# Block means of the second batch's values from high and low parts, at a later place, and fewer identity products at the start

### What is the reference?

```python
# q, k, v: (2, 8, 768, 64) float32; block = 32, window = 16
k_sum = k.reshape(B, H, nb, block, D).max(axis=3)
v_sum = v.reshape(B, H, nb, block, D).mean(axis=3)
scores_l = where(|i - j| < window, scale * q @ k.T, -1e9)
scores_s = scale * q @ k_sum.T + log(block)
a = softmax(concat([scores_l, scores_s]))
x = a @ concat([v, v_sum])                      # attention, 1536 rows of 512
x = (silu(x @ w_gate) * (x @ w_val)) @ w_out    # dense layer
out[mask_e] = gate_w * eom * (relu(x[mask_e] @ w1[e]) @ w2[e])   # for each expert e
```

### Which lines change?

Before the first scores 9 identity products are issued instead of 15, and the two runs of 3 after the first batch's means are gone. Those means are now made chunk by chunk in another bank, with the turn of the second query tile between the second and third chunk. The second batch's means move from before half step 7 to behind the query turn between half steps 10 and 11. For them ScalarE copies each chunk of the values to float32r (`high_v`), VectorE subtracts that from the values (`low_v`), and TensorE takes twelve float32r products instead of six float32 ones. The high parts lie where the raw keys were, so the copies wait for the last key turn.

```diff
-    TURN_ORDER = [("k", i) for i in range(TPB)] + [("q", 0), ("sum", 0), ("q", 1), ("q", 2), ("q", 3)]
+    TURN_ORDER = [("k", i) for i in range(TPB)] + [("q", 0), ("q", 1), ("sum", 0), ("q", 2), ("q", 3)]
...
+        vh = at("vh", X1, [P, CHUNKS, H, J, D], F32R)
+        vl = at("vl", X1 + 12 * KB, [P, CHUNKS, H, J, D], F32R)
...
-            return TURN_B
+            return PV_B if what == ("sum", 0) else TURN_B
... GpSimd
             low_w(2)
-            place_sums(1, 0, 2)
             low_w(3)
-            place_sums(1, 2, TPB)
+            place_sums(1, 0, TPB)
... TensorE
+            def sum_parts():
+                pe.wait_ge(mean_r, 1)
+                need(pe, turn_emptied, turn_before(("sum", 1)))
                 for c in range(CHUNKS):
+                    pe.wait_ge(v_split, c + 1)
                     lo = NBLK - BPC - c * BPC
                     for j in range(J):
+                        pe.matmul(ps[0:NBLK, TURN_B, :], blockmean_r[:, lo:lo + NBLK], vh[:, c, :, j, :],
+                                  start=(c == 0 and j == 0), stop=False)
+                        mm = pe.matmul(ps[0:NBLK, TURN_B, :], blockmean_r[:, lo:lo + NBLK], vl[:, c, :, j, :],
+                                       start=False, stop=(c == CHUNKS - 1 and j == J - 1))
                 mm.then_inc(turn_filled, 1)
...
-            keep_warm(PV_B, 15)
+            keep_warm(PV_B, 9)
             pe.wait_ge(built, 3)
             scores(0)
             scores(1)
             sum_values(0)
-            keep_warm(PV_B, 3)
+            sum_values(1)
             turn_q(1)
-            keep_warm(PV_B, 3)
+            sum_values(2)
...
             half_step(6)
-            sum_values(1)
             half_step(7)
...
                     turn_q(n // G + 1)
+                if n == UPB:
+                    sum_parts()
                 half_step(2 * s + 1)
... ScalarE
+            def high_v(c):
+                act.wait_ge(v_in[c], 32)
+                act.wait_ge(turn_filled, TURN["k", 2 * TPB - 1] + 1)
+                act.activation(vh[:, c, :, :, :], vraw[:, c, :, :, :], ACT.Copy).then_inc(v_high, 1)
...
-            copy_sums(1)
             high_w(3)
+            for c in range(CHUNKS):
+                high_v(c)
             tanh(4)
             exponentials(UPB)
... VectorE
+            dve.wait_ge(built, CONSTS)
+            dve.tensor_copy(blockmean_r[:, :], blockmean[:, :]).then_inc(mean_r, 1)
             for c in range(CHUNKS):
                 sum_keys(c, 0)
...
             masked(UPB)
+            low_v(0)
             gate(UNIT_STEP - 1)
+            low_v(1)
             gated(UNIT_STEP - 1)
+            low_v(2)
```

More of the change, by code:

```diff
@@ L115, in sparse_attention_moe @@
     TURN_ORDER += [("x", TPB - 3), ("x", TPB - 2), ("k", TPB), ("k", TPB + 1), ("x", TPB - 1)]
-    TURN_ORDER += [("k", TPB + i) for i in range(2, TPB)] + [("sum", 1)]
+    TURN_ORDER += [("k", TPB + i) for i in range(2, TPB)]
     for n in range(UPB, UNITS):
@@ L119, in sparse_attention_moe @@
             TURN_ORDER += [("q", n // G + 1)]
+        if n == UPB:
+            TURN_ORDER += [("sum", 1)]
         if n % G == 1 and n // G > TPB:
@@ L224, in sparse_attention_moe @@
         rden = own("rden", [P, HG])
+        blockmean_r = own("blockmean_r", [P, 2 * NBLK - BPC], F32R)
         wr = own("wr", [P, KT, 2 * E])
@@ L290, in sparse_attention_moe @@
         sums_out = sem("sums_out")
+        mean_r = sem("mean_r")
+        v_high = sem("v_high")
+        v_split = sem("v_split")
         q_in = [sem(f"q_in{r}") for r in range(2)]
@@ L827, in turn_x, with sum_values @@
                 turn(("x", t), x_flat, KT)
-            def sum_values(b):
+            def sum_values(c):
                 pe.wait_ge(built, CONSTS)
-                need(pe, turn_emptied, turn_before(("sum", b)))
+                pe.wait_ge(v_in[c], 16)
+                lo = NBLK - BPC - c * BPC
+                for j in range(J):
+                    mm = pe.matmul(ps[0:NBLK, turn_bank(("sum", 0)), :], blockmean[:, lo:lo + NBLK], vraw[:, c, :, j, :],
+                                   start=(c == 0 and j == 0), stop=(c == CHUNKS - 1 and j == J - 1))
+                if c == CHUNKS - 1:
+                    mm.then_inc(turn_filled, 1)
+            def sum_parts():
+                pe.wait_ge(mean_r, 1)
+                need(pe, turn_emptied, turn_before(("sum", 1)))
                 for c in range(CHUNKS):
-                    pe.wait_ge(v_in[c], 16 * (b + 1))
+                    pe.wait_ge(v_split, c + 1)
                     lo = NBLK - BPC - c * BPC
                     for j in range(J):
-                        mm = pe.matmul(ps[0:NBLK, TURN_B, :], blockmean[:, lo:lo + NBLK], vraw[:, c, :, j, :],
-                                       start=(c == 0 and j == 0), stop=(c == CHUNKS - 1 and j == J - 1))
+                        pe.matmul(ps[0:NBLK, TURN_B, :], blockmean_r[:, lo:lo + NBLK], vh[:, c, :, j, :],
+                                  start=(c == 0 and j == 0), stop=False)
+                        mm = pe.matmul(ps[0:NBLK, TURN_B, :], blockmean_r[:, lo:lo + NBLK], vl[:, c, :, j, :],
+                                       start=False, stop=(c == CHUNKS - 1 and j == J - 1))
                 mm.then_inc(turn_filled, 1)
@@ L1173, in copy_sums @@
                 need(act, sums_out, TPB * b)
-                act.activation(vsum[:, :, 0:D], ps[0:NBLK, TURN_B, :].rearrange("p (h d) -> p h d", h=H),
+                act.activation(vsum[:, :, 0:D], ps[0:NBLK, turn_bank(("sum", b)), :].rearrange("p (h d) -> p h d", h=H),
                                ACT.Copy).then_inc(turn_emptied, 1)
+            def high_v(c):
+                act.wait_ge(v_in[c], 32)
+                act.wait_ge(turn_filled, TURN["k", 2 * TPB - 1] + 1)
+                act.activation(vh[:, c, :, :, :], vraw[:, c, :, :, :], ACT.Copy).then_inc(v_high, 1)
             def copy_q(t):
@@ L1258, in _ @@
             exponentials(0)
+            copy_q(1)
             copy_sums(0)
-            copy_q(1)
             for t in range(TPB - 1):
@@ L1299, in _ @@
                     exponentials(n + 1)
+                if n == UPB:
+                    copy_sums(1)
                 if s % 2 == 0:
@@ L1628, in _, with low_v @@
                 gated(s)
+            def low_v(c):
+                dve.wait_ge(v_high, c + 1)
+                dve.tensor_tensor(vl[:, c, :, :, :].rearrange("p h j d -> p (h j d)"),
+                                  vraw[:, c, :, :, :].rearrange("p h j d -> p (h j d)"),
+                                  vh[:, c, :, :, :].rearrange("p h j d -> p (h j d)").bitcast(F32), ALU.subtract)\
+                   .then_inc(v_split, 1)
             masked(UPB)
+            low_v(0)
             gate(UNIT_STEP - 1)
+            low_v(1)
             gated(UNIT_STEP - 1)
+            low_v(2)
             for n in range(UPB, UNITS):
```

### What does the profiler show before the change?

How to read it: one execution, slowest core, us unless ns; L and a number is a source line. 1 busy time by engine, 2 the same in 40 slices (tenths; PEclk the granted TensorE clock), 3 DMA queues, 4 the chain that set the end, 5 groups by cost and what they waited for, 6 DMA issues and landing times.

```text
span 595.7 us, 10156 instructions
## 1 busy us (share of the span) xinstructions
PE 574.6 (96%) x3722; PEld 503.2 (84%) x3723; DVE 219.7 (37%) x432; ACT 213.6 (36%) x399; POOL 205.3 (34%) x175
## 2 busy tenths in 40 slices
PE   6999999999999999999999999998999999999993
PEld 5578788989999888999999988887878888888882
DVE  3496434555447221125522323246590023600000
ACT  4476433445445110223222242230233334434341
POOL 4426251223566100112233133000275455553542
PEclk9999999999999999999999999997899999999998
DMA  9999932211532300021221035000663114211110
GB/s 213 180 210 234 199 92 54 56 37 36 177 113 65 90 35 35 19 72 35 72 71 36 2 142 176 19 35 19 225 218 106 53 35 158 72 35 53 37 54 19
DMA packets 86714, 53.44 MB, mean 90 GB/s; under 512 B 46479, under 2 KB 77199, under 8 KB 86672
## 3 DMA queue, kind: packets, MB, share of 16 engines
q1 hardware_dynamic: 84352, 45.52, 30.3%
q0 software_dynamic: 2320, 7.34, 3.7%
HBM read 46.56 MB, written 6.55 MB: 89 GB/s over the span
## 4 chain that ended last, share of the span: by engine, by line
PE 92%; DVE 3%; issue 1%; DMA 1%; SPq 1%; ACT 1%; POOL 0%; POOLq 0%; DVEq 0%; ACTq 0%
PE ps L860 12%; PE ps L862 11%; PE ps L861 11%; PE ps L1068 8%; PE ps L1070 8%; PE ps L1069 8%; PE ps L876 6%; PE ps L878 6%; PE ps L877 5%; PE ps L772 2%; PE ps L811 2%; PE ps L764 2%; PE ps L837 2%; PE ps L1091 2%; PE ps L904 2%; PE ps L787 2%
## 5 line engine op out<-in xcount | busy, mean ns | idle before, releaser
L860 PE MATMUL ps<-xTh,wh 128*128 128x384 f32 x384 | 132.9, 346 | 0.0
L862 PE MATMUL ps<-xTh,wl 128*128 128x384 f32 x384 | 128.8, 335 | 0.0
L861 PE MATMUL ps<-xTl,wh 128*128 128x384 f32 x384 | 128.5, 335 | 0.0
L651 POOL TENSOR_TENSOR wl<-wraw,wh 128x1024 fp32r<-128x1024 f32 x24 | 58.8, 2454 | 183.2 <-ACT wh L1206 183.2
L860 PEld LDWEIGHTS ps<-xTh,wh 128*128 128x128 f32 x384 | 72.1, 188 | 2.5 <-issue 2.0
L861 PEld LDWEIGHTS ps<-xTl,wh 128*128 128x128 f32 x384 | 72.2, 188 | 0.0
L862 PEld LDWEIGHTS ps<-xTh,wl 128*128 128x128 f32 x384 | 72.1, 188 | 0.0
L1219 ACT ACTIVATE th<-ps 128x384 f32<-128x384 f32 x48 | 23.6, 492 | 114.5 <-PE ps L862 114.5
L876 PE MATMUL ps<-woh,ah 128*128 128x512 f32 x144 | 57.2, 397 | 0.6 <-DVE acts L1499 0.6
L1490 DVE SCALAR_TENSOR_TENSOR u<-th,ps 128x384 f32<-128x384 f32 x48 | 26.6, 553 | 80.8 <-ACT th L1219 80.8
L878 PE MATMUL ps<-woh,al 128*128 128x512 f32 x144 | 56.2, 390 | 0.0
(11 more groups left out here) (194 smaller groups left out, 905.4 us busy)
## 6 DMA issues: line engine op xcount, KB each, us to landing
staged<-in_moe_w SPq DMA_DIRECT2D x24, 512.0 KB, 4.1
wraw<-in_moe_w_gate SPq DMA_DIRECT2D x24, 256.0 KB, 3.1
wraw<-in_moe_w_val SPq DMA_DIRECT2D x24, 256.0 KB, 3.4
vw<-in_v SPq DMA_DIRECT2D x20, 192.0 KB, 5.3
kraw<-in_k SPq DMA_DIRECT2D x12, 256.0 KB, 4.9
qraw<-in_q SPq DMA_DIRECT2D x12, 256.0 KB, 5.7
vraw<-in_v SPq DMA_DIRECT2D x6, 512.0 KB, 7.0
woraw<-in_moe_w_out SPq DMA_DIRECT2D x12, 256.0 KB, 4.5
```

Source lines behind the costliest of these rows:

```text
L651: pool.tensor_tensor(wl[:, r, :, :], wraw[:, r, :, :], wh[:, r, :, :].bitcast(F32), ALU.subtract)\
L860: pe.matmul(o, wh[:, n % 2, part, col], xTh[b][:, t, tok], start=(t == 0), stop=False)
L861: pe.matmul(o, wh[:, n % 2, part, col], xTl[b][:, t, tok], start=False, stop=False)
L862: mm = pe.matmul(o, wl[:, n % 2, part, col], xTh[b][:, t, tok], start=False, stop=(t == KT - 1))
```

### What were the times without the change?

| what | before |
|---|---|
| median of 3 runs | 596.22 us (594.64 to 596.3) |
| profiled execution, own time | 597.54 us |
| its span in the profile | 595.7 us |
| TensorE (PE) busy | 574.6 us, 96% |
| VectorE (DVE) busy | 219.7 us, 37% |
| ScalarE (ACT) busy | 213.6 us, 36% |
| GpSimd (POOL) busy | 205.3 us, 34% |
| TensorE's share of the chain that ended last | 92% |

### What was predicted before the run?

TensorE, busy for 96% of the span, was taken to set the time wherever the change acts. The start's 2.3 us and the middle's net 1.2 us gave 3.5 us off 596.2: 592.7 us, range 590.5 to 595.2.

### Faster or slower?

The edit saved 0.56% of the run time.

The changed kernel took 593.41 us (median of 11 runs, 592.38 to 596.0), the kernel before 596.93 us (median of 11, 594.64 to 599.29). The ratio is 0.9944, with an interval of 0.9924 to 0.9964: 3.3 us less (2.1 to 4.5), and the interval lies clear of 1.

What follows compares the result with a forecast made beforehand.

Steps and rivals of the forecast that it cites:

- the start: From the first scores through the first batch's means: fewer identity products free about 2.5 us of TensorE, counted as 2.3.
- the second batch's means: Middle of the kernel: single-pass products replace float32 means, a gain of 2.4 us, net 1.2 us after two new stalls.
- The identity products behind the first batch's means: After the first batch's means: both runs of identity products go, about 1.5 us together; the query turn costs what it did.
- The identity products ahead of the first scores: Before the first scores: 9 products instead of 15 let scores begin near 14.1 us, after the key extension, gaining 1.1 us.
- The two new stalls: Around batch 2's means: scores wait 0.4 us for the key extension, means 0.8 us for the query turn's copy and hand-overs.
- the strongest way to a slower kernel: Batch 2's copies and subtractions fall between tanh and gate; all 6.6 us reach TensorE, about 599 us; slower had chance 0.05.

### Why was the prediction right?

The forecast was 592.7 us, 3.5 us less than before, out of 2.3 us at the start and 1.2 us at the second batch's means; measured were 593.41 us and 3.3 us (2.1 to 4.5). The main cause is that TensorE, which sets the time, was relieved at two places, and the runs bear out the two parts separately: with only the start changed the kernel took 2.5 us less than before (1.5 to 3.5), with only the second batch's means changed 1.7 us less (0.8 to 2.6). The two add up to more than the 3.3 us, but within these intervals. In the traces the weights turn behind the second batch's means comes at 86.55, 85.00 and 85.73 us in three executions of the changed kernel and at 88.52 us in the one of the kernel before, and the stretch that follows, up to the last product that ranks rows for the experts, takes 320.6 to 320.7 us in every trace: what TensorE was spared is kept that far.

**The identity products behind the first batch's means: right.** The forecast gave them about 1.5 us. From the first scores to the third unit's scores every trace without them takes 6.94 or 7.00 us, every trace with them 8.37 us, which is 1.4 us. The query turn between the chunks of the means costs there about what it cost before (0.59 us of the chain against 0.53). No run takes the products away without the new order of the means.

**The identity products ahead of the first scores: right in size at the full pace, and hidden in most of the traces.** The forecast had the scores wait for the extension of the keys from then on, at about 14.1 us, and gain 1.1 us. In one execution of the changed kernel whose key turns had reached the full pace they start at 14.28 us, released by the extension; with fifteen products and the full pace they start at 15.29 and 15.30 us, so six products are worth 1.0 us. In the four other traces with nine products the third key turn ran at about half the pace (1.97 us for eight instructions instead of 1.09), the nine products took longer than the extension, and the scores began at 15.11 to 15.96 us. The one trace with fifteen products and a slow start has them at 16.19 us, so there the gain is 0.2 to 1.1 us. The forecast took the one trace at hand, with the full pace in all its key turns, as the rule and left the pace out. With fifteen products the third key turn is slow too, in one of three traces, so the loss does not fall on the changed kernel alone. But how often each pace comes was not counted, and it is in part luck that the 2.3 us counted for the start and the 2.5 us measured lie so close.

**Did fewer identity products bring the slow pace? The traces say no.** It is there in the key turns, before the first product that differs, and traces with fifteen products show it as well. All eight traces begin at the slow pace: the first twelve instructions of identity products take 2.93 us, 0.24 us each. In the kernel before and the first trace of the changed kernel the full pace is there by the first key turn, in others only later, and in three not before the key turns are over. In two traces, one with nine products and one with fifteen, it came and was lost again; the granted clock of the former was 0.50, the level of 1.2 GHz, from 9 to 14 us. The Trainium skill's page "TensorE: Matmul & The Clock Gate" (Part 1) says that the array starts throttled and that the same kernel shows a different number of slow products from run to run; these traces agree, with zero to all three groups of key turns slow. Putting the fifteen products back and nothing else gave 595.32 us, slower than the changed kernel's 593.41 us, so they do not earn their time. By the medians the six products would be worth 1.9 us, by the starts in the traces 0.2 to 1.1 us; the trace with the fifteen put back is of the fastest of twelve executions, 592.57 us, and what makes the difference in their median stays open.

**The means of the second batch: right, with each term close.** Twelve products of 512 columns were forecast at 2.8 us and took 2.94 us of the chain, instead of 5.26 us. The Trainium skill's page "FP8 and Floating Point Precision" (TensorE Precision Notes) gives a true float32 product four passes; by that the six float32 products are twenty-four passes. Taking a product of a float32r part for one pass, as the forecast did, gives an estimate of half the time; the ratio measured is 1.8 (5.26 to 2.94), with 0.40 us for the first of the twelve and 0.23 us for each of the others. The two new stalls were forecast at 0.4 us and 0.8 us and measured at 0.64 us (scores waiting for the extension) and 0.73 us (means waiting for the copy of the query turn that shares their bank). From the third unit's scores to the turn of the weights behind the means, the traces with the new means take 63.65 to 63.76 us and those with the old ones 64.81 and 64.86 us: 1.1 us gained, where 1.2 was forecast.

**The parts pay, the place costs.** With float32 means at the later place, and no copies and subtractions, that same stretch took 66.20 us, 2.5 us more than with the parts and 1.3 us more than at the old place, and the kernel 596.79 us, within the measurement of the kernel before (0.9971 to 1.0002). So the later place is not a gain. That it is the price for having the high and low parts ready in time is argued and not shown by a run: their copies wait for the last key turn, which ended at 67.69 us in the changed kernel's first trace, and no run makes the parts at the old place.

**The copies and subtractions stayed off the path.** That they would all reach TensorE was the strongest way to a slower kernel, at 599 us. The three copies took 2.94 us together, the subtractions 2.06, 1.21 and 1.21 us, the first beside a GpSimd subtraction of 2.41 us; in the first trace of the changed kernel the last ended at 79.81 us, 1.70 us before the first of the new means at 81.51 us, whose wait was for the query copy that ended at 81.41 us. From 72.53 to 80.77 us TensorE had no gap.

### What carries over to other kernels?

Where one engine is full, count a change by what it takes from that engine and by the new waits that the shorter stretch uncovers: here 2.3 us saved on the second batch's means left 1.1 us, as the next step's input was not ready yet and the new place shared a bank. Splitting a float32 product into a high and a low part pays when the other engines have room for the copy and the subtraction ahead of time. Filler products cost their time wherever TensorE would otherwise go on (1.4 us behind the first batch's means), and a single trace's start does not tell the pace that TensorE has there in the next execution.

### What did the runs show of the hardware that was not expected?

The granted clock in the records does not show the slow pace in which TensorE begins. In the third trace of the changed kernel it reads 1.00 from the start to 16 us, while the timeline has the first identity products and all the turns of the keys at the slow pace:

```profile
1.57 2.93 PE L780 MATMUL ps<-ident 128*128 128x128 f32 x12 [1.57 <-POOL ident L588]
...
10.06 1.97 PE L772 MATMUL ps<-ident,kraw 128*128 128x128 f32 x8 [0.44 <-DMA kraw<-in_k]
```

Before 16 us the record shows half the clock only in the two traces where the full pace had come and was lost again. The durations of equal products decide there.

The other surprise was VectorE beside GpSimd. The forecast had taken 1.1 us for each subtraction; the first took 2.06 us while GpSimd was subtracting, the two others 1.21 us each without it:

```profile
73.11 2.41 POOL L660 TENSOR_TENSOR wl<-wraw,wh 128x1024 fp32r<-128x1024 f32 x1 [1.35 <-ACT wh L1233]
74.55 2.06 DVE L1663 TENSOR_TENSOR vl<-vraw,vh 128x1024 fp32r<-128x1024 f32 x1
```

The two overlap for 0.97 us here, and the subtraction is 0.85 us longer; in the second trace of the changed kernel they overlap for 1.45 us, and it takes 2.53 us, 1.32 us longer. The key extension shows the same: 0.76 us in the first batch, with GpSimd idle, and 1.51 us in the second (both in the kernel before), 0.89 us of it beside a GpSimd subtraction and with ScalarE idle; so for the extension the ScalarE copies, which also run beside the first subtraction, cannot be the cause. No run moves the GpSimd work, so this is a reading of overlaps. By it, an extension of 0.76 us would have ended at 71.59 us in the changed kernel, before the 71.89 us from which TensorE waited for it: an estimate by which the 0.64 us of waiting come from GpSimd's work at that moment.
